# Attention hash: two matmuls of 384 columns per head in place of four of 192

### What does this kernel compute?

```python
q_bits = (np.einsum('bhsd,dk->bhsk', q, proj) > 0).astype(np.int64)
k_bits = (np.einsum('bhsd,dk->bhsk', k, proj) > 0).astype(np.int64)
powers = 2 ** np.arange(n_bits)
q_bucket = np.sum(q_bits * powers, axis=-1)
k_bucket = np.sum(k_bits * powers, axis=-1)
mask = q_bucket[:, :, :, None] == k_bucket[:, :, None, :]
scores = scale * np.matmul(q, k.transpose(0, 1, 3, 2))
scores = np.where(mask, scores, -1000000000.0)
scores = scores - np.max(scores, axis=-1, keepdims=True)
attn = np.exp(scores)
attn = attn / (np.sum(attn, axis=-1, keepdims=True) + 1e-09)
return np.matmul(attn, v).astype(np.float32)
```

### What was edited?

The hash of a head is issued in two matmuls of 384 columns, in tiles 1 and 4 of the head, where before four of 192 columns stood in tiles 0, 1, 3 and 4. The columns, the bank and the reader stay. The waits of a whole half now stand ahead of its one matmul.

```diff
--- before.py
+++ after.py
@@ -71,8 +71,7 @@
 Q_MARKS, K_MARKS = slice(64, 64 + MARKS), slice(96, 96 + MARKS)
 HASHED = slice(64, 96 + MARKS)
 WHOLE = 64 + MARKS
-HASH_AT = {0: (0, slice(0, HALF // 2)), 1: (0, slice(HALF // 2, HALF)),
-           3: (1, slice(0, HALF // 2)), 4: (1, slice(HALF // 2, HALF))}
+HASH_AT = {1: 0, 4: 1}
 V_SCALE = 2.0 ** 6
 X_SCALE, X2_SCALE = 2.0 ** 6, 2.0 ** 9
 W_SCALE, W2_SCALE = 2.0 ** 6, 2.0 ** 5
@@ -1962,15 +1961,12 @@
 
         @block.tensor
         def _(pe):
-            def hash_tokens(g, c, r, turn, part=slice(0, HALF), bank=psH):
-                cols = slice(c * HALF + part.start, c * HALF + part.stop)
-                if part.start == 0:
-                    if c == 0:
-                        pe.wait_ge(stack_loaded[r], 32 * turn + 32)
-                    reached(pe, hash_taken, 2 * g + c - 2)
-                last = pe.matmul(bank[HASHED, part], proj2[:, :], qk_stack[r][:, cols], start=True, stop=True)
-                if part.stop == HALF:
-                    last.then_inc(hash_done, 1)
+            def hash_tokens(g, c, r, turn, bank=psH):
+                if c == 0:
+                    pe.wait_ge(stack_loaded[r], 32 * turn + 32)
+                reached(pe, hash_taken, 2 * g + c - 2)
+                pe.matmul(bank[HASHED, 0:HALF], proj2[:, :], qk_stack[r][:, c * HALF:(c + 1) * HALF],
+                          start=True, stop=True).then_inc(hash_done, 1)
 
             def scores(i, g, q, r, head_r, turn=0, opening=False):
                 if q == 0:
@@ -2056,7 +2052,7 @@
                     if first and s == 2:
                         hash_tokens(2, 0, 0, 1)
                     elif not last and q in HASH_AT and not (first and s < 2):
-                        hash_tokens(2 * j + r + 2, HASH_AT[q][0], r, j + 1, HASH_AT[q][1])
+                        hash_tokens(2 * j + r + 2, HASH_AT[q], r, j + 1)
                     turn(i, s % 2)
                     if first and s == 0:
                         hash_tokens(1, 1, 1, 0)
```

### Where does the old version spend its time?

One profiled execution on the slowest core, in us unless ns is written; L12 is line 12 of the kernel. 1 busy time (PEld: TensorE's weight loads), 2 busy tenths in 40 slices (PEclk: granted clock), 3 DMA queues, 4 the chain that ended last, 5 costly groups with the idle time before them and its releaser, 6 DMA issues.

```text
span 1323.2 us, 31362 instructions
## 1 busy us (share of the span) xinstructions
PE 1282.3 (97%) x12075; PEld 1013.7 (77%) x12075; DVE 952.8 (72%) x1550; ACT 766.8 (58%) x1429; POOL 737.8 (56%) x859
## 2 busy tenths in 40 slices
PE   7999999899999999999999999999999999998997
PEld 3777677786478888888888888888888886556675
DVE  6999999766766777676677777768655654567984
ACT  6999999764254545555454455555534474226672
POOL 4666687633557867777786877777645500121211
PEclk9999999999999999999999999999999999999999
DMA  7454451011453442433434143323400222567950
GB/s 181 115 135 113 115 121 54 1 49 53 130 186 111 125 123 95 134 101 130 144 105 160 45 144 109 98 87 88 160 2 17 65 96 81 186 203 270 349 177 21
DMA packets 128740, 154.83 MB, mean 117 GB/s; under 512 B 9296, under 2 KB 88696, under 8 KB 128608
## 3 DMA queue, kind: packets, MB, share of 16 engines
q1 hardware_dynamic: 126144, 149.63, 37.0%
q0 software_dynamic: 2240, 3.35, 0.7%
q10 hardware_dynamic: 224, 0.02, 0.0%
HBM read 115.59 MB, written 39.36 MB: 117 GB/s over the span
## 4 chain that ended last, share of the span: by engine, by line
PE 72%; DVE 9%; ACT 6%; POOL 6%; issue 4%; DMA 2%; SPq 0%; ACTq 0%; POOLq 0%; DVEq 0%
PE ps L2098 7%; PE ps L2100 7%; PE ps L2099 7%; PE ps L2157 6%; PE ps L2159 6%; PE ps L2158 6%; PE ps L1999 5%; PE ps L2074 5%; PE ps L2078 5%; PE ps L2077 5%; PE ps L1987 3%; PE ps L1989 2%; PE ps L1971 2%; DVE h_ring L1574 2%; DMA w_parts<-w1a 1%
## 5 line engine op out<-in xcount | busy, mean ns | idle before, releaser
L2098 PE MATMUL ps<-x,w 128*128 128x256 f16 x1344 | 366.9, 273 | 3.4 <-DVE x L1446 1.5
L2099 PE MATMUL ps<-x,w 128*128 128x256 f16 x1344 | 366.6, 273 | 0.0
L2100 PE MATMUL ps<-x,w 128*128 128x256 f16 x1344 | 366.6, 273 | 0.0
L2157 PE MATMUL ps<-w_seven,h_ring 128*128 128x256 f16 x1008 | 275.1, 273 | 9.0 <-DVE h_ring L1574 5.5
L2158 PE MATMUL ps<-w_seven,h_ring 128*128 128x256 f16 x1008 | 274.9, 273 | 0.0
L2159 PE MATMUL ps<-w_seven,h_ring 128*128 128x256 f16 x1008 | 274.9, 273 | 0.0
L2098 PEld LDWEIGHTS ps<-x,w 128*128 128x128 f16 x1344 | 131.2, 98 | 27.9 <-ACT parts L1128 3.8
L2100 PEld LDWEIGHTS ps<-x,w 128*128 128x128 f16 x1344 | 131.3, 98 | 15.4
L2099 PEld LDWEIGHTS ps<-x,w 128*128 128x128 f16 x1344 | 131.3, 98 | 15.0
L868 POOL TENSOR_TENSOR parts<-parts 128x256 f32<-128x256 f32 x72 | 77.0, 1070 | 101.6 <-ACT parts L1121 100.6
L2157 PEld LDWEIGHTS ps<-w_seven,h_ring 128*128 128x128 f16 x1008 | 98.4, 98 | 24.8 <-DVE h_ring L1574 8.3
(11 more groups left out here) (265 smaller groups left out, 3236.9 us busy)
## 6 DMA issues: line engine op xcount, KB each, us to landing
w_ready<-w_out SPq DMA_DIRECT2D x48, 448.0 KB, 4.6
w_seven<-w_ready SPq DMA_DIRECT2D x42, 512.0 KB, 5.1
w_parts<-w1a SPq DMA_DIRECT2D x128, 128.0 KB, 2.7
w_parts<-w2a SPq DMA_DIRECT2D x48, 256.0 KB, 2.9
w_in<-w1b SPq DMA_DIRECT2D x4, 2048.0 KB, 8.8
w_in<-w2b SPq DMA_DIRECT2D x4, 2048.0 KB, 9.8
w_in_b<-w1b SPq DMA_DIRECT2D x4, 2048.0 KB, 11.0
w_in_b<-w2b SPq DMA_DIRECT2D x4, 2048.0 KB, 9.4
```

The costliest lines, as they stand in the source:

```text
L2098: pe.matmul(acc, w_hi, x_hi, start=(opens and kt == 0), stop=False, skip_group_check=not opens)
L2099: pe.matmul(acc, w_hi, x_lo, start=False, stop=False, skip_group_check=not opens)
L2100: last = pe.matmul(acc, w_lo, x_hi, start=False, stop=(kt == 1), skip_group_check=not opens)
L2157: pe.matmul(acc[:, p, :], a_hi, b_hi, start=begins, stop=False, skip_group_check=True)
```

### How long did it take before?

| | |
|---|---|
| device time, median of 3 runs | 1326.46 us (1326.2 to 1326.49) |
| profiled execution, its own time | 1325.04 us |
| its span in the profile | 1323.2 us |
| TensorE busy | 1282.3 us (97%) |
| VectorE busy | 952.8 us (72%) |
| ScalarE busy | 766.8 us (58%) |
| GpSimd busy | 737.8 us (56%) |
| hash matmuls of 192 columns, records | 108, mean 344 ns |
| hash matmuls of 384 columns, records | 10 |

### What was predicted before the run?

TensorE was taken to bound the attention loop narrowly, with ScalarE and VectorE close behind. About 0.2 us saved per head over 14 heads made 2.8 us, giving 1323.6 us, range 1321.6 to 1326.6 us.

### What happened to the run time?

Run time stayed within half a per cent, up by 0.21%.

| | before | after |
|---|---|---|
| device time, median | 1325.7 us (10 runs, 1324.23 to 1327.47) | 1328.28 us (10 runs, 1325.69 to 1330.12) |
| ratio to before | | 1.0021, 95% interval 1.0012 to 1.0029 |
| span of the profiled execution | 1323.2 us | 1327.0 us |
| TensorE busy | 1282.3 us | 1277.8 us |
| VectorE busy | 952.8 us | 957.2 us |

The kernel became 0.21% slower, though TensorE is busy for 4.5 us less.

What follows compares the result with a forecast made beforehand.

Steps and rivals of the forecast that it cites:

- The price of the pieces: Hash on TensorE: a pair of halves costs 0.90 to 0.96 us, a whole one 0.78 to 0.81 us.
- 3.2 to 4.1 us less work: TensorE, whole kernel: some 27 pairs merged, each removing one repeated load and fill of 0.12 to 0.15 us.
- nearly all of it on the chain: Attention loop: nearly all of TensorE's 3.2 to 4.1 us less work was said to lie on the chain.
- ScalarE's floor of 13.94 us: Attention loop: ScalarE busy 13.94 us of a 14.50 us head, the limit once TensorE saves a little.
- the sum: Attention loop: about 0.2 us saved per head over 14 heads, 2.8 us.
- No reader waits longer, for the hash is done a tile ahead of ScalarE's read.: Attention loop: ScalarE's read of the moved hash was claimed to wait no longer; no size given.
- The rival: Attention loop: delayed VectorE can't catch up, some 0.2 us lost in each of 14 heads, 1329.2 us; slower given 0.08.
- the extra 0.33 us: Tiles 1 and 4 of a head: each carries 0.33 us more once it holds a whole hash.
- the long tiles: Tiles 1 and 4 of a head, which carry 0.33 us more after the change.
- the short ones: Two tiles in a row without a hash; VectorE needs about 2.3 us a tile, giving back part of 0.25 us per head.

### Why was the prediction wrong?

The forecast was 1323.6 us, 2.8 us faster than the 1326.46 us known then. The kernel became slower: 1328.28 against 1325.7 us, ratio 1.0021 (1.0012 to 1.0029).

**The main cause.** The half hash that stood in tile 0 of each head was moved to tile 1. In tile 0 it ran ahead of transposes that wait for VectorE in any case; in tile 1 it stands in a stretch that TensorE leads, from the transposes of tile 0 to the scores issued in tile 3, and ScalarE waits for results of that stretch. With the first half of the hash alone made whole in tile 1, and the second left as it was, two heads took 28.97 us, just as with the full change, against 28.57 us before. Tile 1 had room for a half hash (left out, it saved nothing) and not for a whole one. Seven pairs of heads at 0.40 us are 2.8 us, and the medians differ by 2.6 us.

**The price of the pieces was right.** A pair of halves was to cost 0.90 us and a whole one 0.78 us. After the change the whole one takes 0.77 us in the chain. TensorE's busy time fell by 4.5 us (1282.3 to 1277.8 us) where 3.2 to 4.1 us less work were forecast, but that is no measure of the price, for busy time also moves with the waits (see the end).

**The step that failed.** The prediction said that TensorE sets the pace of the loop and that the saved work lies "nearly all of it on the chain". It took this from TensorE being busy 14.46 of 14.50 us and from a chain that named no other engine. The 14.50 us were read as one head, but a head takes 14.28 us (half of 28.57), so ScalarE's floor of 13.94 us was too high as well: over six heads it is busy 13.67 us a head. The runs refute the step. With the second half of the hash whole in tile 4, and the first half split over tiles 0 and 1, two heads took 28.57 us, as before, so that merge saved nothing. With the hash of tile 1 then left out altogether, 0.45 us less per head, they still took 28.57 us. With a further half hash put into tile 0 of the changed kernel, 0.9 us more for two heads, they took 29.07 against 28.97 us. With all four halves kept and only moved to tiles 1 and 4 they took 28.98 us: the merge was worth nothing in the loop and the move cost everything. The Trainium skill (Perfetto Trace Analysis, "Identifying the Most-Contended Engine") sends one to the engine with the highest occupancy, and warns that for TensorE the busy share of matmuls is not a good measure of how close one is to roofline. The warning fits this case, though the page gives another reason for it, that pipelined instructions look smaller: over six heads TensorE was busy 85.43 of 85.70 us, and the same work was done in 83.67 us once ScalarE's order was changed.

**What held the loop.** A ring of waits through three engines. One link of it is shown by runs. ScalarE casts k of a later head into a buffer that the scores of tile 5, issued in tile 3, still read; the exponential of tile 4 stood behind that cast; and TensorE's next scores need that exponential. With the exponential put ahead of the cast, and nothing else touched, the changed kernel's two heads fell from 28.97 to 28.45 us (0.9987 of the kernel before, 0.9978 to 0.9996), and those of the kernel before from 28.57 to 27.89 us (0.9974, 0.9964 to 0.9984). The wait at that cast, 0.28 and 0.17 us in turn, was in the trace of the kernel before, and was not used in the sum. The link doesn't explain the difference between the two kernels, though: with the exponential first in both, the change costs 0.56 us for two heads in place of 0.40. In the changed kernel with the exponential first, the chain of waits leads from the whole hash of tile 1 and its transposes to ScalarE's reads and VectorE's low half, past no cast. That this second way carries the cost is read from the trace; no run cut it.

**"No reader waits longer, for the hash is done a tile ahead of ScalarE's read."** True of the read of the hash, and beside the point. The transposes behind it come later: ScalarE's wait for transposes, 0.21 us in tile 0 before, became 0.38 us in tile 1.

**The rival.** The strongest way to the other side was that VectorE, delayed by the long tiles, can't catch up in the short ones, so that each head pays the extra 0.33 us once, less what the merge saves, some 0.2 us, 1329.2 us in all. The period grew by 0.20 us per head and the time was 1328.28 us, so the size was right, in part by luck. That a head pays once was right: with the second half whole in tile 4 alone the period stayed at 28.57 us, and only tile 1 did harm. That the merge's saving makes the price smaller was not: with nothing merged and all four halves in tiles 1 and 4 the period was 28.98 us. That it is VectorE which fails to catch up was not tested by itself. This rival was given a chance of 0.08, which fits the forecast's view that TensorE leads everywhere.

**What stays open.** In the kernel with all halves in tiles 1 and 4 the whole time (1330.44 us) is longer than its period says. The two fastest kernels took 1319.64 and 1321.58 us at the same 27.89 us for two heads; their intervals to the kernel before overlap, and in the profiled executions the difference lies behind the attention loop, which leaves its cause open. All periods are from one profiled execution of each kernel. That kernels which differ in other places agree (28.57 us three times, 28.97 to 28.98 us four times) speaks for them. Nor is it shown exactly how much slack tile 4 has; another half hash there cost 0.56 us for two heads, of 0.9 us.

The experiments also gave a kernel faster than both: the first half split over tiles 0 and 1, the second whole in tile 4, and the exponential ahead of the cast, 1319.64 us, 0.9956 of the kernel before (0.9942 to 0.9970).

### What carries over to other kernels?

Filler work on an engine that is busy all the time can still be free or dear, by its place: put it ahead of something that has to wait for another engine anyhow, and before you move it, ask of each place what waits for that engine next. When several engines are each busy for nearly all of a loop (here 99.7, 96 and 93%), look for the ring: an instruction that stands in an engine's queue behind a wait it doesn't need is a link that a change of order can cut. Try it with the smallest step: the cast moved behind one exponential saved 0.52 us for two heads, both casts moved a tile later cost 0.60 us. Then compare the two kernels with the link cut in both, for the first link found need not be the one that makes them differ. And in a loop read the period from the starts of one recurring instruction: here it was steady to 0.02 us within an execution, where whole times scattered by 3 us and more and could not have told most of these kernels apart.

### What did the runs show of the hardware that was not expected?

A chain that names one engine alone isn't proof that the engine is the limit: in the kernel before, the chain from 96 to 130 us held 99.7% TensorE, and with the second half of its hash made whole, 0.45 us of TensorE work per head could be left out with no change of the period (28.57 us for two heads). TensorE's busy time counts more than its work: over six heads it was 85.43 us before and 83.67 us for the same TensorE instructions, with only ScalarE's order changed.
